# Gate columns per Fourier batch, folds first, early second-layer weights and a nested loop in a Fourier and two-layer expert kernel

## The diff under test

- The gate columns of one expert are computed in every Fourier batch (one half in the middle, one at its end) into a buffer of their own, and copied beside the weights when that expert's turn comes. The turned weights have one buffer in place of two, loaded half by half.
- VectorE does four folds of the next batch before the first spectrum, and the routing of the last batch comes later; TensorE does the counts after unit 6. ScalarE's exponentials and rows are reordered likewise. The batches are unrolled on all engines but GpSimd. The fourth expert's weights are prepared ahead of the last routing.
- The second layer's weights are loaded by ScalarE's queue in the last eight blocks of the first layer, one expert a block, with one semaphore per expert; the second layer waits for each expert apart. An expert has at least one block.
- The zero rows behind the first layer's output are written half by SyncE, half by ScalarE.
- TensorE's loop body of the first layer holds two blocks and an inner loop of twice two blocks, in place of six blocks.

```diff
-            load_expert(3, turned=False)
-            for r in range(2):
-                load_w2t(3, r)
...
+            for b in range(1, B - 1):
+                if b + 2 < B:
+                    next_x(b + 2, 0)
+                    next_x(b + 2, 1)
+                load_w2t(b - 1, 1)
+                load_w2t(b, 0)
+                if b in (1, 3):
+                    for q in range(2):
+                        load_w((b - 1) // 2, q)
...
             sp.wait_ge(sm["table"], 1)
             pad_rows(sp, k, rows0, sm["pad_out"])
-            for i in (6, 7):
-                for r in range(2):
-                    load_w2t(i, r)
...
-                v.tensor_copy(wv[:, :, D:W2C], x_ps).then_inc(sm["ext_in"], 1)
+                v.tensor_copy(wv[:, :, D:W2C], wext[:, i].rearrange("p (c e) -> p c e", c=FC)).then_inc(sm["ext_put"], 1)
...
+            def ext_columns(i):
+
+                dve.wait_ge(sm["ext"], 2 * i + 2)
+                v.tensor_copy(wext[:, i].rearrange("p (c e) -> p c e", c=FC), x_ps).then_inc(sm["ext_in"], 1)
...
-                ahead(0)
-                spectrum(b, 0)
-                ahead(1)
...
                 else:
+                    for i in range(4):
+                        ahead(i)
+                    spectrum(b, 0)
+                    if b >= 2:
+                        ext_columns(b - 2)
+                    ahead(4)
+                    ahead(5)
                     largest(b - 1, opp)
+                    spectrum(b, 1)
+                    ahead(6)
                     route_first(b - 1, opp)
-                spectrum(b, 2)
-                ahead(4)
...
+                    spectrum(b, 2)
                     route_b(b - 1, T1, ids[:], opp, oob[:])
-                ahead(5)
-                ahead(6)
...
             largest(B - 1, 1)
+            weight_scales(3)
+            weight_high(3)
+            weight_low(3, 0)
             route_first(B - 1, 1)
-            weight_scales(3)
             route_b(B - 1, T1, ids[:], 1, oob[:])
+            weight_low(3, 1)
...
                 if first:
                     feature_0(1)
+                else:
+                    extend(b - 1, 0)
                 unit(b, 4)
                 unit(b, 5)
-                if prep is not None:
-                    extend(prep, 0)
-                    extend(prep, 1)
                 if first:
                     feature_0_turned()
-                else:
-                    counts(b - 1)
                 now(0)
                 unit(b, 6)
+                if not first:
+                    counts(b - 1)
                 now(2)
                 if prep is not None:
                     weight_total(prep)
                 unit(b, 7)
                 now(4)
+                if not first:
+                    extend(b - 1, 1, prep)
...
             if first_layer:
-                sp.wait_ge(sm["w_out"], 16 * 2 * E)
-
-                sp.wait_ge(sm["h_done"], 4 * NB)
-                for e in range(E):
-                    load_parts(sp, k, 1, w1_parts, w2_parts, e, 0)
-                sp.wait_ge(sm["y_done"], NB)
-                for e in range(E):
-                    load_parts(sp, k, 1, w1_parts, w2_parts, e, 1)
+                sp.wait_ge(sm["table"], 1)
+                pad_rows(sp, k, rows[1], sm["pad_out_sp"], range(E // 2))
+                sp.wait_ge(sm["pad_out_sp"], 16 * (E // 2))
...
-                    for i in range(STEPS):
-                        block(STEPS * n + (5 + i), 1 - i % 2, (STEPS // 2) * n + (3 + i // 2), n if i == 0 else None)
+                    block(STEPS * n + 5, 1, (STEPS // 2) * n + 3, n)
+                    block(STEPS * n + 6, 0, (STEPS // 2) * n + 3)
+                    with pe.Fori(0, STEPS // 2 - 1) as j:
+                        block(STEPS * n + 2 * j + 7, 1, (STEPS // 2) * n + j + 4)
+                        block(STEPS * n + 2 * j + 8, 0, (STEPS // 2) * n + j + 4)
...
+            def next_w1(e):
+
+                act.wait_ge(sm["h_done"], 4 * (NB - E + e + 1))
+                load_parts(act, k, w1_parts, w2_parts, e, 0)
+
+            def next_w2(e):
+
+                act.wait_ge(sm["y_done"], NB - E + e + 1)
+                if e == E - 1:
+                    act.wait_ge(sm["w_out"], 16 * 2 * E)
+                load_parts(act, k, w1_parts, w2_parts, e, 1)
...
-                pad_rows(act, k, rows[1], sm["pad_out"])
-                act.wait_ge(sm["pad_out"], 16 * E)
+                pad_rows(act, k, rows[1], sm["pad_out"], range(E // 2, E))
+                act.wait_ge(sm["pad_out"], 16 * (E // 2))
```

More of the change, by code:

```diff
@@ L70 @@
 TAIL = 3
+PREP_IN = {2: 0, B - 2: 1, B - 1: 2}
 INIT_EMB, INIT_GATES, INIT_F0, INIT_F1, INIT_G0 = 17, 24, 28, 31, 32
@@ L198, in build_program @@
         wall = sb("wall", [P, E, WEXP], F16)
-        w_ready = [sem(f"w_ready{l}") for l in range(2)]
+        w_ready = [sem(f"w_ready{e}") for e in range(E)]
         k = dict(small=small, ident=ident, tri=tri, ones=ones, ones_f=ones_f, zrow=zrow, wscale=wscale, winv=winv,
@@ L214, in wait_alone, with load_parts @@
     eng.sem_inc(passed)
-def load_parts(sp, k, layer, w1_parts, w2_parts, e, q):
+def load_parts(eng, k, w1_parts, w2_parts, e, q):
     c0, src = ((0, w1_parts), (2 * KC * F, w2_parts))[q]
-    src = src[layer][e]
-    sp.dma_start(k["wall"][:, e, c0:c0 + src.shape[-1]], src).then_inc(k["w_ready"][layer], 16)
+    src = src[1][e]
+    eng.dma_start(k["wall"][:, e, c0:c0 + src.shape[-1]], src).then_inc(k["w_ready"][e], 16)
 def load_weight(sp, t, dst, q, done):
@@ L294, in fft_phase @@
     assert used[0] <= 6 * WEXP, used
-    w2t = sb("w2t", [P, 2, KC, F // 2])
+    w2t = sb("w2t", [P, KC, F // 2])
+    wext = sb("wext", [P, E, FC * E])
     g_all = sb("gt", [P, 4, H])
@@ L365, in fft_phase @@
         "initpool", "x_in0", "x_in1", "fold", "s_done", "ev_done", "g_done", "d_done", "ab_done",
-        *(f"w_in{q}_{p}" for q in range(2) for p in sorted(set(STAGE))), "w2t_in0", "w2t_in1", "w_sumsq", "w_all", "corr", "w_scale", "w_hi0", "w_hi1", "w_lo",
-        "ext", "ext_in", "rc", "tri_done", "exd", "exp_done", "dest_ok", "row_built", "mid_built", "mid_out", "mid_in",
+        *(f"w_in{q}_{p}" for q in range(2) for p in sorted(set(STAGE))), "w2t_in", "w_sumsq", "w_all", "corr", "w_scale", "w_hi0", "w_hi1", "w_lo",
+        "ext", "ext_in", "ext_put", "rc", "tri_done", "exd", "exp_done", "dest_ok", "row_built", "mid_built", "mid_out", "mid_in",
         "dvA", "dvB", "dvW", "zrow", "onehot", "pool_passed", "table", "table_ps", "pad_out")}
@@ L431, in load_w2t @@
             def load_w2t(i, r):
-                if i:
-                    sp.wait_ge(sm["ext"], 2 * (i - 1) + r + 1)
-                sp.dma_start(w2t[:, r].rearrange("p k f -> p (k f)"), a["w2_turned"][PREP[i], r]).then_inc(sm[f"w2t_in{r}"], 16)
+                if i or r:
+                    sp.wait_ge(sm["ext"], 2 * i + r)
+                sp.dma_start(w2t[:].rearrange("p k f -> p (k f)"), a["w2_turned"][PREP[i], r]).then_inc(sm["w2t_in"], 16)
             def next_x(b, h):
@@ L464, in _ @@
             load_w2t(0, 0)
-            load_w2t(0, 1)
-            load_w(0, 0)
-            load_w(0, 1)
             sp.wait_ge(sm["zrow"], 2)
@@ L473, in _, with load_expert @@
             next_x(2, 1)
[L474 to L486, removed]
-                    for r in range(2):
-                        load_w2t(i, r)
+            for b in range(1, B - 1):
[7 more added lines that the diff above has]
+                        load_w((b - 1) // 2, q)
+            def load_expert(i):
                 for q in range(2):
@@ L492, in _ @@
             load_expert(2)
-            load_expert(3, turned=False)
-            for r in range(2):
-                load_w2t(3, r)
[L496 to L503, removed]
+            load_expert(3)
+            load_w2t(E - 2, 1)
+            load_w2t(E - 1, 0)
+            load_expert(4)
+            load_expert(5)
+            load_expert(7)
+            load_w2t(E - 1, 1)
+            load_expert(6)
             sp.wait_ge(sm["table"], 1)
             pad_rows(sp, k, rows0, sm["pad_out"])
-            for i in (6, 7):
-                for r in range(2):
-                    load_w2t(i, r)
+            sp.wait_ge(sm["pad_out"], 16 * E)
             sp.wait_ge(sm["zero_rows"], 32)
@@ L648, in batch @@
                     w_squares(prep, 1)
+                if not prev:
+                    act.wait_ge(sm["init"], INIT_G0)
+                both_signs(b, par, 0)
                 if prev:
                     exps(b - 1)
-                else:
-                    act.wait_ge(sm["init"], INIT_G0)
-                both_signs(b, par, 0)
-                rows_1(0, 2)
                 even_n(b, 3)
                 both_signs(b, par, 2)
+                rows_1(0, 2)
+                both_signs(b, par, 4)
                 rows_1(2, 4)
-                both_signs(b, par, 4)
                 rows_1(4, 6)
@@ L664, in _ @@
             batch(0, 0, 0)
[L665 to L670, removed]
```

(123 more changed lines are left out.)

## The computation

```python
X = np.fft.fft(np.fft.fft(x, axis=1), axis=2).real      # x: 8 x 3072 x 256
x = X.reshape(24576, 256)
for layer in (0, 1):                                     # each with its own 8 experts
    logits = x @ w_gate            # layer 1: normalised x @ normalised emb.T / tau
    e = argmax(logits); p = softmax(logits)[e]
    x = p * (relu(x @ w1[e]) @ w2[e])                    # w1: 256 x 1024, w2: 1024 x 256
```

## Baseline

| What | Value |
| --- | --- |
| time, median of 3 runs | 2778.15 us (2778.01 to 2784.16) |
| profiled execution | 2784.51 us, its span 2782.7 us |
| busy: TensorE, VectorE, ScalarE, GpSimd | 2593.8, 1640.9, 1140.4, 738.1 us |
| of 140 to 260 us (Fourier batches): TensorE, VectorE, GpSimd | 98.1, 95.7, 87.0 us |
| of 340 to 410 us (Fourier tail): TensorE, VectorE, ScalarE | 30.7, 43.5, 36.3 us |
| granted clock 140 to 260 us; 340 to 410 us | 0.81 to 1.00; 0.50 |
| GpSimd busy 380 to 390, 390 to 400, 400 to 410 us | 5.45, 0.66, 0.00 us |
| TensorE busy of 1680 to 2730 us (second layer) | 1050 of 1050 us |

### Profiler output for the unedited kernel

The page is one execution under the profiler, slowest core; times in us unless marked ns, Lnnn a source line. Parts: engine busy times, 40 slices in busy tenths (PEclk is TensorE's granted clock), DMA queues, the critical chain, the costliest instruction groups (busy, mean ns, idle before and its releaser), DMA issues. The chain is left out here.

```text
span 2782.7 us, 79332 instructions
## 1 busy us (share of the span) xinstructions
PE 2593.8 (93%) x21956; PEld 2247.6 (81%) x21957; DVE 1640.9 (59%) x5481; ACT 1140.4 (41%) x2732; POOL 738.1 (27%) x715
## 2 busy tenths in 40 slices
PE   6878649999999999999999949999999999999997
PEld 4556448888888888888888738888888888888886
DVE  6988655788787777787877723333333333333332
ACT  1545544555444555454544413333333333333332
POOL 0577741222222222222222201111111111111111
PEclk9889759999999999999999979999999999999999
DMA  7454752222222222222221351111111111111110
GB/s 290 176 176 152 261 163 70 84 76 76 76 76 74 77 76 80 76 76 75 76 73 61 152 191 47 48 49 44 49 47 47 49 48 46 50 45 49 46 45 18
DMA packets 97764, 243.07 MB, mean 87 GB/s; under 512 B 17469, under 2 KB 40009, under 8 KB 90960
## 3 DMA queue, kind: packets, MB, share of 16 engines
q1 hardware_dynamic: 66400, 163.59, 18.7%
q0 software_dynamic: 29040, 75.94, 7.6%
q10 hardware_dynamic: 2176, 2.11, 0.3%
HBM read 144.14 MB, written 101.24 MB: 88 GB/s over the span
## 5 line engine op out<-in xcount | busy, mean ns | idle before, releaser
L1423 PE MATMUL m_y_ps<-wall,m_h 128*128 x9888 | 1133.0, 275 | 6.3 <-ACT m_h L1489 2.8
L1399 PE MATMUL m_h_ps<-m_xT,wall 128*128 128x256 f16 x9888 | 1118.6, 273 | 6.7 <-issue 3.4
L1423 PEld LDWEIGHTS m_y_ps<-wall,m_h 128*128 128x128 f16 x9888 | 962.3, 98 | 140.8 <-issue 11.3
L1399 PEld LDWEIGHTS m_h_ps<-m_xT,wall 128*128 x9888 | 969.0, 98 | 124.1 <-issue 7.9
L1489 ACT ACTIVATE m_h<-m_h_ps 128x512 f16<-128x512 f32 x824 | 484.0, 598 | 867.9 <-PE m_h_ps L1399 866.6
L1596 DVE SCALAR_TENSOR_TENSOR m_h<-m_h_ps,m_h 128x512 f16<-128x512 f32 x824 | 550.8, 689 | 379.7 <-ACT m_h L1489 363.1
L1772 POOL DMA_INDIRECT rows<-m_xout,m_dest x206 | 233.8, 1135 | 850.4 <-DVE m_xout L1680 817.0
L1772 POOL DMA_INDIRECT out<-m_xout,m_dest x206 | 200.3, 972 | 964.3 <-ACT m_xout L1497 931.0
L526 POOL DMA_INDIRECT rows<-rowbuf,dest x192 | 224.2, 1168 | 152.2 <-ACT rowbuf L569 102.4
L1508 ACT ACTIVATE m_sq<-m_y_ps 128x256 f32<-128x256 f32 x206 | 77.0, 379 | 355.4 <-PE m_y_ps L1423 355.4
L1497 ACT ACTIVATE m_xout<-m_y_ps,m_sc 128x256 f32<-128x256 f32 x412 | 172.2, 471 | 121.0 <-DVE m_sc L1632 109.8
(11 more groups left out here) (221 smaller groups left out, 1744.6 us busy)
## 6 DMA issues: line engine op xcount, KB each, us to landing
m_xin<-rows SPq DMA_DIRECT2D x206, 258.0 KB, 2.6
wall<-in_x_fold SPq DMA_DIRECT2D x16, 1536.0 KB, 8.8
m_wf<-in_moe_w SPq DMA_DIRECT2D x32, 512.0 KB, 5.7
w_parts<-m_wparts SPq DMA_DIRECT2D x16, 1024.0 KB, 8.7
wall<-w_parts SPq DMA_DIRECT2D x16, 1024.0 KB, 13.8
wall<-in_moe_w SPq DMA_DIRECT2D x28, 512.0 KB, 7.3
w2t<-in_w_turned SPq DMA_DIRECT2D x16, 512.0 KB, 4.7
rows<-m_xout,m_dest POOLq DMA_INDIRECT x206, 3.0
```

Of the source, the lines that this page charges most:

```text
L1399: last = t.matmul(h_ps[:, f // 2, f % 2, :], w[:, wp, c, f * P:(f + 1) * P], xT[:, par, xp, c, :], start=(n == 0), stop=(n == 3 * KC - 1))
L1423: last = t.matmul(y_ps[:, r, 0:cols], h[:, par, hp, f, r * P:(r + 1) * P], w[:, wp, f, 0:cols], start=(n == 0), stop=(n == 3 * FC - 1))
```

## Timing with the edit

Run time went down by 0.68%.

The changed kernel takes 2761.9 us (median of 4 runs, 2759.87 to 2762.53) against 2779.63 us (4 runs, 2778.01 to 2784.16): a ratio of 0.9932, 95% interval 0.9918 to 0.9945, 17.7 us less. 40 us had been forecast. The profiled execution after has a span of 2759.6 us, 23.1 us less than the one before, which was itself about 5 us above its median.

A forecast was written before the change was run, and what follows sets the result against it. It took TensorE's and VectorE's waits on each other, GpSimd's last scatters and the gap between layers as limits. Fourier stage 26, loop 1 and gap 13 sum to 40: 2778 - 40 = 2738 us, 2714 to 2761 in 8 of 10 cases.

The forecast's parts named there:

- Tail and batches of the Fourier stage: Fourier stage: removed tail waits and shorter batches together give 26 us rather than 40, since not all counts.
- the tail: End of the Fourier stage: TensorE's 23.1 us and VectorE's 26.0 us waits should go with weights loaded a batch at a time.
- the bound by GpSimd: Fourier stage's end: GpSimd's last scatters run past 390 us of a stage ending near 408, so not all gain counts.
- The batches within it: Fourier stage: earlier folds and later counts cut TensorE's waits for routing, 3 us for each of six batches, about 18.
- some 40 us: Length taken for a Fourier batch, which by TensorE's and VectorE's busy times could shrink by a fifth at most.
- The nested loop: First layer's TensorE loop: nesting it is worth 0 to 3 us, entered as 1 in the sum.
- Its own loop shows no cost: First layer: TensorE waits 5.7 and 2.8 us for VectorE and ScalarE, while its own loop costs nothing visible.
- The forecast's way to the slower side: Batches 5 us slower each, tail gain lost, inner jump 1 us in each of 16 turns: 2790 us; slower 0.04.
- Between the layers: Gap of 23 us from block table to second layer's first rows shrinks by about 13 us.
- The halving over two queues: Between the layers: eight zero blocks, 16.4 us by one engine, halved over two queues with weights mostly in; part of 13 us.

## Review

### Why the forecast had the side right and the size wrong

**The main cause.** The forecast was 40 us, and 17.7 were measured, because the Fourier stage gave some 13 us in place of 26 and the first layer's loop lost some 8 in place of gaining 1. In the Fourier stage VectorE ended 25.2 us earlier, but GpSimd only 2.2, and the next stage's first rows were asked for another 10.0 us behind GpSimd's last scatter; in the first layer, nesting the loop slowed some blocks of each turn. In the two profiled executions the Fourier stage ended 16.0 us earlier, the gap between the layers shrank by 11.6 us, and the first layer grew by 5.7 us. Single executions differ by some 3 us in the Fourier stage: the first layer began at 403.9, 406.6, 406.5 and 406.3 us in four kernels with the changed stage, at 419.9 and 417.1 in two with the old one, 12.7 us apart in the mean. Likewise the gap was 28.0, 28.4, 28.4 and 27.5 us with the weights early and halved zero rows, 39.6, 40.9 and 40.2 without, 12.1 apart; and the first layer 1184.7, 1186.3 and 1186.8 us with the nested loop, 1179.0, 1178.7 and 1176.9 with six blocks lying well, 7.7 apart. -12.7 - 12.1 + 7.7 gives -17.1 us, close to the 17.7 measured.

**Tail and batches of the Fourier stage: 26 us forecast, 16.0 in the pair of profiles, 12.7 in the mean.** The forecast took 23.1 us of TensorE's waits for the turned weights and 26.0 us of VectorE's for the weight sums as stalls of one chain. They fell to 6.4 and 10.4 us, and VectorE's last work moved from 413.2 to 388.0 us. That these 25 us are close to the 26 is luck: the batches gave 4.5 of them where 18 were forecast, the tail the rest, where about 8 were. The step that failed is the bound by GpSimd. The forecast saw that GpSimd's last scatters run past 390 us and took off 14 us for that and for the later routing, but it put what follows the last scatter at nothing. It also had the stage end near 408 us, where VectorE's last work ended at 413.2 and the next rows were asked for at 414.4. Before the change the next stage waited for VectorE (first rows 1.2 us behind its last work); after it, for GpSimd, whose last scatter ended at 388.5 us, with the first rows asked for at 398.5. With the scatters of the last batch left out of the changed kernel, the rows were asked for at 388.7, 1.2 us behind VectorE, and the ratio went from 0.9932 to 0.989; left out of the kernel before, they still followed VectorE by 1.2 us. The 10 us could have been read from the profile before: its last scatter ended at 2773.5 us and the span at 2782.7, 9.2 later:

```profile
2772.51 0.97 POOL L1772 DMA_INDIRECT out<-m_xout,m_dest  x1 [0.30 <-issue]
```

A part of the 10 us is the landing of the last scatter, 3.1 us from its issue, for which GpSimd's program waits; the rest was not taken apart.

**The batches within it: 3 us each forecast, 18 in all; they gave about 4.5.** The forecast bounded a batch by the busy time of TensorE and VectorE, which let it shrink by a fifth, and left GpSimd out. VectorE's routing of the last batch ended at 345.3 us before and 340.8 after. A batch had not "some 40 us": from its second to its eighth batch TensorE's counts stood 36.9 us apart before and 35.9 after. In the kernel after, GpSimd's scatters of the first seven batches run almost without a gap from 90.2 to 344.0 us, 36.3 us for the 24 of a batch: GpSimd had no room to follow a faster TensorE. Before, they ran from 89.1 to 343.0 us, with pauses of 2.2 to 4.3 us between most batches; the change filled the pauses, but the scatters took longer, so GpSimd was no earlier. ScalarE's wait for row buffers, 38.8 us, stood in the trace of before and pointed there; it grew to 54.0. That GpSimd's pace sets the batches was read from the traces only; no run made the scatters of the batches cheaper.

**The nested loop: 0 to 3 us gained forecast, 5.7 lost in the pair of profiles, 7.7 in the mean, and yet it saved the change.** "Its own loop shows no cost" was right of the kernel before, as the loop lay then; the step that failed is that nesting could only gain. Against a loop of six blocks that lies well, it costs some 8 us over its 16 turns. The block behind the inner jump took 12.06 us in the mean in place of 11.81, the block behind the outer jump 11.49 in place of 11.32 (most other blocks take 11.17). With six blocks in one body the first of the two took 11.9 us or more in 6 of its 16 turns, nested in 13 of them. In one turn TensorE stands 0.8 us between turning the rows and the down-product in the changed kernel:

```profile
576.35 0.63 PE L1372 MATMUL m_t_ps<-ident,m_xin 128*128 128x128 f32 x4
577.80 5.58 PE L1413 MATMUL m_y_ps<-wall,m_h 128*128 x48 [0.82 <-DVE m_h L1616]
```

With six blocks in one body, well placed, it does not in the same turn:

```profile
579.16 0.64 PE L1374 MATMUL m_t_ps<-ident,m_xin 128*128 128x128 f32 x4
579.63 5.56 PE L1415 MATMUL m_y_ps<-wall,m_h 128*128 x48
```

The row names VectorE, but the values that this down-product reads had been ready for more than 9 us in both kernels; what differs is the loop. What in the jump takes the time stays open. The forecast's way to the slower side had priced it at 1 us a turn, where some 0.5 us was measured, and then held it unlikely.

What the forecast had no thought of is the loop's place. The unrolled batches lengthen TensorE's program, so the old loop of 1650 instructions (6.45 of the pieces of 16.4 KB in which code is loaded) would have lain across 8 pieces instead of 7. With the old loop kept, the kernel took 2863.7 us, ratio 1.0284, and loaded 9 pieces of code again in each turn; with 137 idle instructions ahead of it, which put it back into 7 pieces, 2754.2 us; and the kernel before, untouched but for 119 such instructions, which put its loop into 8 pieces, 2866.2 us in place of 2779.1. The nested loop (1109 instructions) lies in 6 pieces and is loaded once. So of two ways to keep the code resident the change took the dearer one: 2761.9 us nested, ratio 0.9932, against 2754.2 us, ratio 0.9908. The Trainium skill, "Runtime: NRT & Kernel Launch", section Instruction fetch mechanics, gives TensorE 128 KiB of instruction memory, refilled in blocks of 16 KiB, and says that a taken branch whose target is outside the current window of two pages waits until that page is fetched. The packets of 16.4 KB agree with the blocks; the window of two does not agree, since a loop in 7 pieces was loaded once here. An estimate from the page's 128 KiB, 8 blocks, would fit the counts: a loop in 7 pieces stays, while one in 8 that also reads the piece behind it, 9 in all as counted, does not. That it is this reading ahead was not tested.

**Between the layers: 13 us forecast, 11.6 measured.** The size was right, and the traces agree with the reason that the zero rows ran beside 16 MB of weights: eight of them took 16.4 us to issue before, 9.5 us with the weights early. In the kernel before the weights were asked for between 1580.6 and 1602.6 us, the zero rows from 1606.6 on, and one of the 16 loads of weights took 13.8 us to land in the median (4.9 after the change):

```profile
1580.60 22.00 SPq L221 DMA_DIRECT2D wall<-w_parts  x16
```

The halving over two queues, which the forecast named with it, is worth nothing once the weights are early: with all eight zero blocks issued by one engine the gap was 27.1 us against 28.0. Here too, in the changed kernel and three variants of it, the first rows come 11.7 to 13.0 us behind GpSimd's last scatter.

### What to carry to other kernels

When a chain is shortened, follow the next engine to the end of the stage, with whatever comes behind its last instruction: here GpSimd ended only 2 us earlier and cost 10 us more behind its last scatter, so 25 us saved on VectorE gave 16 in these two executions. Look at the instruction queues of the profile whenever code ahead of a large loop grows or shrinks: a loop that nobody touched can begin to be loaded anew in every turn, and moving it by some hundred instructions was the cheaper of the two cures run here.

### What the runs showed that had not been expected

- 119 idle instructions ahead of a loop made an otherwise untouched kernel about 87 us slower (2779.07 to 2866.19 us), with 162 packets of code in place of 26; 137 of them made another some 105 us faster (ratio 1.0284 to 0.9908).
- Behind GpSimd's last scatter some 9 to 13 us passed before the next stage's first rows, or the end: 10.0, 12.6 and 9.2 us in the three stages of the changed kernel, with the engines' work done in the first and the last.
- A scatter on GpSimd takes 0.97 us at its shortest; the 17 longest scatters of rows in the changed kernel's Fourier stage, 1.9 to 3.1 us each, all overlap VectorE's making of 16-bit weight parts. The Trainium skill, "Trainium Architecture — The Big Picture", section What this means for kernel authors, says that VectorE and GpSimd share a pair of ports under an exclusive lock. The overlaps agree; no run here takes that work of VectorE away.
